# Scaling of packs and projection weights moved to POOL, and products whose result nothing takes, put between the steps of the last attention rounds

## The diff under test

POOL scales the projection weights and the packs of rounds 1 to 3 ahead of its rounds, with a semaphore of its own for the packs; VectorE scales the first packs only. A new helper, `keep_on(n)`, issues products of the identity with itself, n times 128 columns in all, into PSUM bank 3, which nothing reads any more at that time. It is called at seven places of the last iteration (22 blocks of 128 columns), at five of the one before (16), and twice after the loop (4).

```diff
             def pack_scores(i, b):
                 pe.wait_ge(k_in[b], 16 * (i + 1))
-                pe.wait_ge(ps_ready, min(i, 1) + 1)
+                pe.wait_ge(later_ps_ready if i else ps_ready, 1)
...
+            def keep_on(n):
+                pe.wait_ge(q_out[1], number["S", ROUNDS - 1, 1, 1])
+                for x in range(0, n, 3):
+                    w = min(3, n - x)
+                    nc.tensor.matmul(ps[:, 3, 0:w * P].rearrange("p (w c) -> p w c", w=w), ident[:, :],
+                                     ident[:, :].unsqueeze(1).to_broadcast([P, w, P]), start=True, stop=True)
...
             def one_round(j):            # calls only where n == ROUNDS - 1, the last iteration
+                        keep_on(3)
                     logits(n)
...
+                        keep_on(2)
                 turn_logits(n)
...
+                        keep_on(5)
                     column_max(n)
+                        keep_on(4)
...                                       # then max_row(n)
+                        keep_on(4)
                     gather_u(n)
+                        keep_on(2)
...                                       # then turn_u(n)
+                        keep_on(2)
                     slot_inputs(n)
...
             def last_queries():
                 turn_logits(n)
+                keep_on(5)
                 turn_attn(j, 0, 0)
+                keep_on(3)
                 column_max(n)
                 turn_scores(j, 2)
                 project_phi(j)
+                keep_on(2)
                 max_row(n)
+                keep_on(4)
                 gather_u(n)
                 turn_c(n, 0)
+                keep_on(2)
                 turn_attn(j, 0, 1)
...
               .then_inc(den_psum, 1)
+            keep_on(3)
             pe.wait_ge(slot_norm, 1)
             nc.tensor.transpose(ps[:, 6, P:2 * P], acc[:, :], ident[:, :]).then_inc(slotT_psum, 1)
+            keep_on(1)
             pe.wait_ge(slotT_done, 1)
...
         # POOL
+            pool.wait_ge(phi_in, 16)
+            nc.gpsimd.tensor_scalar(phi_sb, phi_sb, 8.0, None, ALU.mult).then_inc(phi_scaled, 1)
+            pool.wait_ge(p_in[1], 16)
+            nc.gpsimd.tensor_scalar(p_all[:, 1:ROUNDS, :, :], p_all[:, 1:ROUNDS, :, :], 0.125, None, ALU.mult)\
+              .then_inc(later_ps_ready, 1)
             for j in range(ROUNDS + 1):
...
         # VectorE
             for j in range(-1, ROUNDS + 1):
-                if j == 0:
-                    scale_packs(1, ROUNDS - 1)
-                    dve.wait_ge(phi_in, 16)
-                    nc.vector.tensor_scalar(phi_sb, phi_sb, 8.0, None, ALU.mult).then_inc(phi_scaled, 1)
```

More of the change, by code:

```diff
@@ L175, in build @@
             "b_exp", "c_exp", "alpha_ready", "d_exp", "e_ready_a"))
-        ps_ready, phi_scaled, a_max, ppn_ready, s_max, s_sub, s_sum, cm_ready, c_sub, m_ready, c_sum, \
+        ps_ready, later_ps_ready, phi_scaled, a_max, ppn_ready, s_max, s_sub, s_sum, cm_ready, c_sub, m_ready, c_sum, \
             slot_norm, dve_step = (sem(n) for n in (
-                "ps_ready", "phi_scaled", "a_max", "ppn_ready", "s_max", "s_sub", "s_sum", "cm_ready", "c_sub",
+                "ps_ready", "later_ps_ready", "phi_scaled", "a_max", "ppn_ready", "s_max", "s_sub", "s_sum", "cm_ready", "c_sub",
                 "m_ready", "c_sum", "slot_norm", "dve_step"))
@@ L430, in one_round @@
                 if c:
+                    if n == ROUNDS - 1:
+                        keep_on(3)
                     logits(n)
@@ L1164, in link, with scale_first_packs @@
                 dve.wait_ge(dve_step, steps[0])
[L1166 to L1169, removed]
+            def scale_first_packs():
+                dve.wait_ge(p_in[0], 16)
+                nc.vector.tensor_scalar(p_all[:, 0, :, :], p_all[:, 0, :, :], 0.125, None, ALU.mult).then_inc(ps_ready, 1)
             def max_a(i, b, g):
@@ L1362, in _ @@
             nc.vector.memset(m_run, VERY_LOW)
-            scale_packs(0, 1)
+            scale_first_packs()
             nc.vector.memset(den, 0.0)
```

## What the kernel has to compute

```python
def sm_attn(qq, kk, vv):
    s = scale * qq @ kk.T            # scale = 1/8
    a = exp(s - s.max(-1)); a /= a.sum(-1) + 1e-9
    return a @ vv
p_packed = sm_attn(p, k, v)          # 8 batches, 8 heads, 576 tokens, 32 packs, head_dim 64
x = sm_attn(q, p_packed, p_packed)   # -> 4608 tokens x 512

logits = x @ phi                     # 32 slots
d = softmax of logits over the tokens; slot_input = d.T @ x       # dispatch
slot_out = relu(slot_input @ w1[e]) @ w2[e]                       # 8 experts, 4 slots each
x = (softmax of logits over the slots) @ slot_out                 # combine

h = x @ w_in; solu = h * softmax(h)
out = ((solu - mean) / sqrt(var + 1e-6) * g_ln) @ w_out
```

## Baseline

| | |
|---|---|
| median of 3 runs | 424.28 us |
| profiled execution | 423.94 us, its span 422.1 us, mean granted clock of TensorE 0.954 |
| busy over the span | PE 89%, DVE 65%, ACT 52%, POOL 26% |
| 40 to 60 us | PE busy 16.17 of 20 us, clock 0.83 |
| 120 to 140 us | PE busy 12.80, clock 0.69 |
| 140 to 160 us | PE busy 17.35, clock 0.72 |
| 200 to 220 us (SoLU loop begins) | PE busy 19.44, clock 1.00 |

### Profiler output for the unedited kernel

How to read it: one execution, slowest core, us unless ns; L and a number is a source line. 1 busy time by engine, 2 the same in 40 slices (tenths; PEclk the granted TensorE clock), 3 DMA queues, 4 the chain that set the end, 5 groups by cost and what they waited for, 6 DMA issues and landing times.

```text
span 422.1 us, 9688 instructions
## 1 busy us (share of the span) xinstructions
PE 375.7 (89%) x3600; PEld 276.2 (65%) x3600; DVE 276.3 (65%) x387; ACT 217.4 (52%) x362; POOL 107.9 (26%) x331
## 2 busy tenths in 40 slices
PE   6867798788857599798999999999999999999996
PEld 5635455554525224574787888888888888888885
DVE  2257288585583484503868888788887888878840
ACT  1527255462523012301757776676767767676641
POOL 0002323413341200001344423323333233332220
PEclk9989699998977589999999999999999999999999
DMA  7999999999885379990036677576675666666551
GB/s 290 396 403 405 394 411 392 414 400 403 303 343 197 115 262 408 408 395 13 2 124 221 231 247 244 175 238 241 223 240 204 222 221 232 226 203 239 205 198 50
DMA packets 48579, 111.20 MB, mean 263 GB/s; under 512 B 4128, under 2 KB 21664, under 8 KB 47392
## 3 DMA queue, kind: packets, MB, share of 16 engines
q1 hardware_dynamic: 48544, 110.71, 71.2%
HBM read 83.96 MB, written 26.74 MB: 262 GB/s over the span
## 4 chain that ended last, share of the span: by engine, by line
PE 73%; DVE 9%; ACT 6%; issue 5%; DMA 3%; SPq 3%; POOL 1%; ACTq 0%; DVEq 0%; POOLq 0%
PE ps L646 15%; PE ps L634 14%; PE ps L635 14%; PE ps L536 4%; PE ps L617 3%; DMA p_all<-p 3%; PE ps L274 3%; PE ps L374 2%; PE ps L561 2%; PE ps L329 2%; PE ps L579 2%; PE ps L401 1%; PE ps L322 1%; PE ps L258 1%; PE ps L296 1%
## 5 line engine op out<-in xcount | busy, mean ns | idle before, releaser
L634 PE MATMUL ps<-wo_hi,u_hi 128*128 128x512 f32 x288 | 112.2, 389 | 0.2 <-ACT u_hi L1088 0.2
L635 PE MATMUL ps<-wo_lo,u_hi 128*128 128x512 f32 x288 | 112.0, 389 | 0.0
L646 PE MATMUL ps<-wo_hi,u_lo 128*128 128x512 f32 x288 | 71.4, 390 | 0.9 <-DVE u_lo L1445 0.9
L646 PEld LDWEIGHTS ps<-wo_hi,u_lo 128*128 128x128 f32 x288 | 53.9, 188 | 12.5 <-DVE u_lo L1445 1.3
L634 PEld LDWEIGHTS ps<-wo_hi,u_hi 128*128 128x128 f32 x288 | 54.1, 188 | 11.8 <-ACT u_hi L1088 0.6
L635 PEld LDWEIGHTS ps<-wo_lo,u_hi 128*128 128x128 f32 x288 | 54.0, 188 | 11.2
L1416 DVE TENSOR_REDUCE st<-ps 128x1 f32<-128x1024 f32 x36 | 43.9, 1222 | 25.5 <-PE ps L617 25.5
L1101 ACT ACTIVATE wslots<-ps,st 128x1024 f32<-128x1024 f32 x36 | 40.2, 1118 | 30.8 <-DVE st L1416 30.8
L1106 ACT ACTIVATE wslots<-wslots,st 128x1024 f32<-128x1024 f32 x36 | 41.5, 1153 | 23.1 <-POOL st L894 23.1
L1426 DVE SCALAR_TENSOR_TENSOR wslots<-ps,wslots 128x1024 f32<-128x1024 f32 x36 | 44.1, 1224 | 9.2 <-ACT wslots L1101 4.8
L1445 DVE TENSOR_TENSOR u_lo<-wslots,u_hi 128x1024 fp32r<-128x1024 f32 x33 | 40.1, 1215 | 6.2 <-ACT u_hi L1094 6.2
(11 more groups left out here) (151 smaller groups left out, 524.2 us busy)
## 6 DMA issues: line engine op xcount, KB each, us to landing
u_dram<-wslots SPq DMA_DIRECT2D x33, 512.0 KB, 2.7
wslots<-u_dram SPq DMA_DIRECT2D x132, 128.0 KB, 2.7
region<-w SPq DMA_DIRECT2D x8, 2048.0 KB, 8.7
wslots<-w SPq DMA_DIRECT2D x6, 2048.0 KB, 16.3
region<-k SPq DMA_DIRECT2D x8, 1152.0 KB, 13.2
region<-q SPq DMA_DIRECT2D x8, 1152.0 KB, 16.4
out<-wslots SPq DMA_DIRECT2D x36, 256.0 KB, 2.3
region<-v SPq DMA_DIRECT2D x4, 1280.0 KB, 12.0
```

Of the source, the lines that this page charges most:

```text
L634: nc.tensor.matmul(ps[:, bank, :], u_hi[buf][:, fc, :], wo_hi[:, fc, :], start=fc == 0, stop=False)
L635: nc.tensor.matmul(ps[:, bank, :], u_hi[buf][:, fc, :], wo_lo[:, fc, :], start=False, stop=False)
L646: last = nc.tensor.matmul(ps[:, bank, :], u_lo[buf][:, fc, :], wo_hi[:, fc, :], start=False, stop=fc == FC - 1)
```

## A guess before measuring

Bound: a chain through all engines with DMA full up to 45 us, then small products and VectorE and ScalarE steps from 116 to 148. Gains of 1 to 1.5 plus 5.5 us, in sum 6.5 to 7, give 417.4 us, range 413.5 to 421.0.

## Measured

New time over old: 0.9841, so faster.

The changed kernel takes 416.67 us (median of 4 runs, 415.99 to 417.48) against 423.51 us before (4 runs): a ratio of 0.9841, 95% interval 0.9803 to 0.9879, so 5.1 to 8.3 us faster and 6.7 at the ratio itself. The span of the profiled execution falls from 422.1 to 414.2 us, TensorE's mean granted clock rises from 0.954 to 0.992.

What follows compares the result with a forecast made beforehand.

Steps and rivals of the forecast that it cites:

- the added products would keep the full clock: 140 to 144 us: full clock gives two gathers 2.6 us, expert products 1.5, turns, merges, slot inputs about 2; together 6.
- the added products would fit their gaps: Between 116 and 148 us: added products take about 11 of 12 us idle, overrunning by perhaps 0.5 us in all.
- everything behind moves with the dispatch: Behind the added products: what follows, weight loads included, is released by them and moves with them, 5.5 us.
- the scaling on POOL would bring 2.9 us at first: Attention start, packs landing at 24.2 us: copy begins about 2.3 us sooner, six turns take 0.9 instead of 1.5; 2.9 us.
- a stop 18 us later: Series of products 18 us later: 3.07 us stop comes at its own time, leaving 1 to 1.5 us of the gain.
- the gain in the turns: Six turns behind the copy of the first scores: 0.9 instead of 1.5 us, if the clock holds.
- The way to a slower kernel: Clock falls all the same, added products take 22 us in gaps of 12, overruns delay next steps; near 431 us.

## Looking back

### Why the prediction was right, and which of its terms were not

The forecast was 417.4 us, the kernel takes 416.67 against 423.51 before: direction and size were right. Two causes of about equal size make the 6.7 us. In the last two dispatches the added products keep TensorE at the full clock, so that the way from the logits of the third round (113 us into the kernel before) to the first expert products takes 30.8 us instead of 35.2. And with the scaling on POOL the attention starts about 2.5 us sooner. Measured alone, the added products brought 2.6 us (1.2 to 4.1) and the scaling on POOL 3.3 (1.9 to 4.6); the whole change is 2.9 us faster than the scaling alone and 3.9 faster than the products alone.

**That the added products would keep the full clock and shorten the dispatch by about 6 us up to the expert products: right against this trace.** TensorE's granted clock in the last dispatch (140 to 144 us) was 0.50, the lower of its two levels, and is 1.00 after the change. Both gathers went from 2.94 to 1.63 us, the first expert products from 3.39 to 1.92. From the third logits to the end of those first expert products the traces differ by 5.9 us: 4.4 up to their start, 1.5 in them. The cause was shown and not only argued: with products in the same places that are 1 to 3 columns wide instead of 128 to 384, the clock fell to 0.50 again, both gathers took 2.94 us, and the kernel took 421.15 us, no better than the scaling on POOL alone at 419.61. The 6 us hold against this one trace of the kernel before; with the scaling alone the clock came back sooner behind each gather, and the way from the third logits to the SoLU loop was 1.8 us shorter without any added product. By the Trainium skill, page "TensorE: Matmul & The Clock Gate", Part 1, the clock gate passes 4 or 8 of every 8 pulses, never 5, 6 or 7. The trace agrees: the granted clock is 0.50 or 1.00, and a window between them, as 120 to 124 us before at 0.58, is one in which the level changed (1.00 up to 120.5 us, 0.50 from 121 us).

**That the added products would fit their gaps: right in the main.** TensorE idled about 12.5 us between the third logits and the first expert products and idles 3.75 now. Many steps still have a gap of 0.16 to 0.55 us ahead of them, as the last gather with 0.22 us, and so are not delayed. Others have none; how much these overrun was not measured.

**That everything behind moves with the dispatch: wrong, and this is the term that was sized too large.** 5.5 us were forecast to arrive. From the third logits to the SoLU loop the kernel with the products alone needs 80.81 us, against 84.88 before and 83.09 with the scaling alone, so 2.3 to 4.1 us arrive, and the products alone measured 2.6 us (1.2 to 4.1). VectorE's sum over w_out takes 7.5 us from the moment slotT is ready, at whatever clock TensorE runs. Before, it ended 0.6 us ahead of the product that needs it; with TensorE faster, TensorE waits 0.92 us. With that product issued two groups later the wait was gone and the kernel took 415.16 us. Another 1.1 us goes in the second expert part ahead of the SoLU loop, around a stop of 0.52 us without a named wait. Such a stop stands there in all four kernels that have the added calls (0.19 to 0.52 us), the one with thin products too, whose gathers are no faster, and in neither of the two that lack them. So it goes with the added instructions and not with the earlier work; its cause is open.

**That the scaling on POOL would bring 2.9 us at first, of which a stop 18 us later eats more than half: the sooner start right, the gain in the turns not shown, the stop wrong, and this term was sized too small.** The first turns began 2.4 us sooner, 0.3 of it for no reason that the change explains. That they took 0.88 instead of 1.55 us is no gain of the change: with the scaling back on VectorE they took 0.87. The stop of 3.07 us inside a series of pack products was taken for something that comes at its own time. It is not: in all four traces with the scaling on POOL it was 0.25 to 1.6 us and TensorE went on at 42.5 to 43.4 us, in both with the scaling on VectorE it was 3.07 us and TensorE went on at 45.6 and 45.9. Instruction traffic on the DMA queues stands in the same two to four microseconds and came 2 us sooner with the work. What the earlier work does meet is data: TensorE waits 0.7 to 1.0 us for k and 1.1 to 1.7 us for v. The shorter stop gives the wait for v back. Around the stop the clock was at its lower level for nearly 7 us with the scaling on VectorE, in both traces, and for 3 to 4 us with it on POOL, in all four: in the changed kernel it was back at 1.00 from 42.5 us on, in the kernel before only from 52 to 54 us. The lead therefore grows: in the changed kernel from 2.5 to 4.2 us at the third logits, in the other three to between 3.3 and 4.0. With the scaling moved and no added products the kernel measured 3.3 us faster (1.9 to 4.6), against the 1 to 1.5 that the prediction kept; with products added that are 1 to 3 columns wide it measured 2.6 (1.5 to 3.7).

The two errors, one to three us too much in the products and about 2 us too little in the scaling, cancelled. That the total came out within 0.8 us is in part luck. The two parts measured alone make 5.9 us, the whole 6.7, which agrees within the intervals.

**The way to a slower kernel** (clock falls all the same, the products take twice as long and delay each step) did not come about in the changed kernel: the clock was 1.00 in every window from 112 to 152 us.

What stays open: whether the stop is a wait for instructions, and why it is so much shorter once the work is 2.5 us earlier. The DMA engines are full in both cases (share 1.04), and no run here changed the order of the instruction queues alone.

### What to carry to other kernels

Where TensorE idles in short gaps between dependent steps, look at the granted clock of that stretch beside the duration of the same product elsewhere; filling the gaps with products that end before the next step can buy the difference. The width of the filler mattered here: 128 to 384 columns kept the clock, 1 to 3 did not. Then walk on down the chain from the place that became faster, and check each operation of another engine that starts at a fixed event and has little slack: here a 7.5 us sum with 0.6 us to spare took 0.9 us back. A "stop without a named wait" inside a series need not be a fixed cost: here it went from 3.07 to between 0.25 and 1.6 us when the work came sooner, so do not count on it to absorb a gain.

### What the runs showed of the hardware that was not expected

- The same stop varies between kernels whose work up to it is the same: in the turns at L401, about 105 us in, it was 0.29 us in the changed kernel and 1.82 us in that with the later sum, which differ only behind it. Over all six traces it was 0.29, 0.40 and four times 1.82 us. That alone is 1.5 us. Such stops may be a part of the 3 to 4 us by which runs of one kernel differ (421.51 to 425.37 for the kernel before), but with one trace of each kernel this is not shown.
- POOL's `tensor_scalar` is far slower than VectorE's on the same tiles: 2.13 us for 128x768 f32 against 0.56, and 0.54 us for 128x128 against 0.22. It costs nothing here, as POOL has no other work until 28.92 us and the packs are needed at 27.68 us. The timeline of POOL in the kernel after:

```profile
23.36 0.54 POOL L904 TENSOR_SCALAR mix<-mix 128x128 f32<-128x128 f32 x1 [21.71 <-DMA mix<-phi]
24.52 2.13 POOL L906 TENSOR_SCALAR p_all<-p_all 128x768 f32<-128x768 f32 x1 [0.62 <-DMA p_all<-p]
```

- TensorE left its full clock in a stretch without any long pause: from 116 to 120 us in the kernel before its longest gap was 1.41 us and it was busy 1.81 of 4 us, and from 120 us on the granted clock was 0.58 and 0.50:

```profile
116.00:120.00 4.00, 1.81 (x42) 1.30 (x42) 3.83 (x10) 1.67 (x3) 1.07 (x1) 1.00 0.92 378
120.00:124.00 4.00, 2.43 (x20) 1.02 (x21) 3.83 (x12) 0.54 (x2) 2.52 (x3) 0.58 0.82 288
```

- A gap of about the same length is not always followed by the lower clock. Behind the wait for v of 1.13 us the changed kernel's 80 pack products ran at 0.50 and took 2.79 us; behind 1.26 us the same products of the kernel with thin products ran at 1.00 and took 1.73 us.
